# Expert stage of a fused attention and mixture-of-experts kernel: rows and intermediate rows turned by VectorE in blocks of 32x32 instead of by TensorE

**Profiler page.** How to read it: one execution, slowest core, us unless ns; L and a number is a source line. 1 busy time by engine, 2 the same in 40 slices (tenths; PEclk the granted TensorE clock), 3 DMA queues, 4 the chain that set the end, 5 groups by cost and what they waited for, 6 DMA issues and landing times.

```text
span 1319.7 us, 20850 instructions
## 1 busy us (share of the span) xinstructions
PE 1309.1 (99%) x6950; PEld 1152.3 (87%) x6950; DVE 915.5 (69%) x2165; ACT 790.5 (60%) x1777; POOL 364.5 (28%) x330
## 2 busy tenths in 40 slices
PE   8999999999999999999999999999999999999999
PEld 7997989999898999999899999988787788888887
DVE  5767869798796969888796978867649762232232
ACT  4776757677685857767585867746447652222222
POOL 6222333242332323233342423211121111111111
PEclk9999999999999999999999999999999999999999
DMA  7432303131131303113131312143729631111110
GB/s 284 156 126 75 108 26 124 29 120 49 53 112 37 111 26 122 47 54 111 37 112 40 109 45 94 39 144 73 255 89 320 241 130 40 48 40 40 47 39 27
DMA packets 61578, 124.66 MB, mean 94 GB/s; under 512 B 11848, under 2 KB 20296, under 8 KB 61360
## 3 DMA queue, kind: packets, MB, share of 16 engines
q1 hardware_dynamic: 44496, 88.98, 20.7%
q10 hardware_dynamic: 10880, 20.97, 4.6%
q0 software_dynamic: 6112, 13.56, 3.2%
HBM read 99.14 MB, written 27.08 MB: 96 GB/s over the span
## 4 chain that ended last, share of the span: by engine, by line
PE 93%; DVE 4%; ACT 1%; DMA 1%; issue 1%; ACTq 0%; SPq 0%; POOL 0%; DVEq 0%
PE h_ps L765 29%; PE y_ps L780 29%; PE y_ps L891 12%; PE h_ps L877 12%; PE pair_ps L746 4%; PE pair_ps L728 2%; PE pair_ps L885 2%; DVE weights_lo L1286 1%; PE t_ps L735 1%; DMA expert_raw<-in_w 1%; PE t_ps L863 1%; DVE products L1313 1%; ACT weights_hi L998 0%; PE h_ps L681 0%; DVE g_lo L1292 0%
## 5 line engine op out<-in xcount | busy, mean ns | idle before, releaser
L765 PE MATMUL h_ps<-rows_t_hi,weights_lo 128*128 128x384 f32 (+1 forms) x772 | 261.0, 338 | 0.2 <-DVE rows_t_lo L1246 0.2
L765 PE MATMUL h_ps<-rows_t_hi,weights_hi 128*128 128x384 f32 (+1 forms) x772 | 260.3, 337 | 0.0
L765 PE MATMUL h_ps<-rows_t_lo,weights_hi 128*128 128x384 f32 (+1 forms) x772 | 258.9, 335 | 0.0
L1313 DVE SCALAR_TENSOR_TENSOR products<-scratch,wide 128x512 f32<-128x512 f32 x297 | 241.9, 815 | 8.5
L780 PE MATMUL y_ps<-weights_hi,g_lo 128*128 128x512 f32 x576 | 229.7, 399 | 1.8 <-DVE g_lo L1292 1.7
L780 PE MATMUL y_ps<-weights_lo,g_hi 128*128 128x512 f32 x576 | 227.2, 394 | 0.0
L780 PE MATMUL y_ps<-weights_hi,g_hi 128*128 128x512 f32 x576 | 226.2, 393 | 0.0
L1073 ACT ACTIVATE scratch<-h_ps 128x384 f32<-128x384 f32 x192 | 94.5, 492 | 209.4 <-PE h_ps L765 208.0
L1292 DVE TENSOR_TENSOR g_lo<-scratch,g_hi 128x384 fp32r<-128x384 f32 x192 | 125.7, 655 | 78.6 <-ACT g_hi L998 74.2
L998 ACT ACTIVATE rows_t_hi<-pair_ps 64x256 fp32r<-64x256 f32 (+2 forms) x195 | 86.3, 442 | 116.7 <-PE pair_ps L885 113.1
L765 PEld LDWEIGHTS h_ps<-rows_t_hi,weights_lo 128*128 128x128 f32 x772 | 145.1, 188 | 12.2 <-DVE rows_t_lo L1246 4.4
(11 more groups left out here) (189 smaller groups left out, 2486.3 us busy)
## 6 DMA issues: line engine op xcount, KB each, us to landing
qk_raw<-in_qk SPq DMA_DIRECT2D x60, 512.0 KB, 3.5
expert_raw<-in_w ACTq DMA_DIRECT2D x30, 512.0 KB, 5.9
expert_raw<-in_w SPq DMA_DIRECT2D x22, 512.0 KB, 5.6
out<-scratch SPq DMA_DIRECT2D x12, 768.0 KB, 3.7
x_rows<-scratch SPq DMA_DIRECT2D x12, 768.0 KB, 5.8
v_raw<-in_v SPq DMA_DIRECT2D x66, 128.0 KB, 2.1
scratch<-in_w ACTq DMA_DIRECT2D x10, 512.0 KB, 5.6
wide<-in_w_out SPq DMA_DIRECT2D x7, 512.0 KB, 5.8
```

The lines of the kernel that those rows point to most:

```text
L765: mm = pe.matmul(h_ps[f % 2][:, begin:end], w[:, f // PAIR, kt, fs], x[:, z, kt, begin:end], start=kt == 0 and n == 0, stop=kt == KT - 1 a ...
L1313: dve.scalar_tensor_tensor(products[:, :], x2_sb[:, t, :], 1.0, gate_w[:, e, :], ALU.mult, ALU.mult, accum_out=logits[:, t, e:e + 1]).then ...
```

**Timings so far.**

- time, median of 3 runs: 1318.35 us (1317.8 to 1319.61)
- profiled execution, own time: 1321.45 us
- its span: 1319.7 us
- TensorE (PE) busy: 1309.1 us, 99%
- weight load (PEld) busy: 1152.3 us, 87%
- VectorE (DVE) busy: 915.5 us, 69%
- ScalarE (ACT) busy: 790.5 us, 60%
- GpSimd (POOL) busy: 364.5 us, 28%
- granted TensorE clock: 0.999 of full speed
- way up of the experts (L877), share of the chain: 12% of the span
- way down of the experts (L891): 12%
- transposes L885 and L863: 2% and 1%

**Reference program.**

```python
def _moe2_ref(x, w_skip, w_gate, w1, w2):        # x (4608, 512), w1 (8, 512, 1024), w2 (8, 1024, 512)
    do_compute = x @ w_skip > 0
    out = x.copy()
    xc = x[do_compute]
    logits = xc @ w_gate
    e_idx = np.argmax(logits, axis=1)
    ...                                          # gate_w: softmax of the logits at e_idx
    for e in range(E):
        mask = e_idx == e
        h = np.maximum(xc[mask] @ w1[e], 0.0)
        y[mask] = gate_w[mask, None] * (h @ w2[e])
    out[do_compute] = xc + y
    return out

def reference(q, k, v, ...):
    x = tokens(_attn_ref(q, k, v))               # attention within chunks of 64 positions
    x = _moe_ref(x, w_in, w_out, s, b)           # (s * relu(x @ w_in)**2 + b) @ w_out
    return _moe2_ref(x, w_skip, w_gate, w1, w2)
```

**Modification.** The twelve TensorE transposes of a tile are gone. Rows are gathered in quarters by four indirect DMAs, 32 tokens by four quarters to a partition group, so that VectorE's transpose of 32x32 blocks gives the turned tile; a fifth indirect DMA fetches the plain rows for the final sum. Intermediate halves are turned in 32x32 blocks by VectorE out of PSUM, written to memory, read back with the blocks on other partitions, and ReLU is applied as they are rounded. The rows of w1 and w2 are laid out to match. TensorE's order becomes: both halves of the way up of tile k+1, then the whole way down of tile k. The weight splits move to the last tile of an expert, and the rows' places and records are loaded three tiles ahead. The diff, cut to its core:

```diff
+        def by_blocks(a):
+            return a.rearrange("p b (a j) -> p a b j", j=32)
+        def in_blocks(a):
+            return a.rearrange("p (a b j) -> p a b j", a=4, j=32)
...
+            def load_places(k, row):
+                if not (isinstance(k, int) and k == 0):
+                    sp.wait_ge(places_ready, 16 * k)
+                for q in range(4):
+                    sp.dma_start(places_raw[32 * q:32 * q + 32, :, :],
+                                 table[bass.ds(row, P), :].rearrange("(a j) o -> j a o", a=4)).then_inc(places_in, 16)
+            def load_record(k, row, place=3):
+                if not (isinstance(k, int) and k < 4):
+                    sp.wait_ge(shifted, 16 * k)
+                sp.dma_start(records[:, 2 * place:2 * place + 2], table[bass.ds(row, P), :]).then_inc(record_in, 16)
+            def write_h(k, f):
+                sp.wait_ge(eh_turned, 2 * k + f + 1)
+                if not (isinstance(k, int) and k < 2):
+                    sp.wait_ge(hl_done, 2 * k)
+                elif k == 1:
+                    sp.wait_ge(hl_done, f + 1)
+                sp.dma_start(h_turned[f].rearrange("p a n -> p (a n)"), h_blocks[:, f, :]).then_inc(eh_written, 16)
+            def read_h(k, f):
+                sp.wait_ge(eh_written, 16 * (2 * k + f + 1))
+                for q in range(4):
+                    sp.dma_start(h_moved[32 * q:32 * q + 32, f, :].rearrange("i (a n) -> i a n", a=4),
+                                 h_turned[f].rearrange("(a i) q n -> q i a n", a=4)[q]).then_inc(eh_moved, 16)
...
+            final = sp.value_load(bounds[0:1, 2 * E:2 * E + 1], min_val=9, max_val=N // P + E)
+            with sp.Fori(2, final) as k:
+                row = row_of(k + 3)
+                write_h(k, 0)
+                load_places(k + 3, row)
+                read_h(k, 0)
+                write_h(k, 1)
+                read_h(k, 1)
+                load_record(k + 3, row)
+            for f in range(2):
+                write_h(final, f)
+                read_h(final, f)
...
-            def gather(count, stored):
+            def gather(count, stored=TILES):
                 pool.wait_ge(x2_stored, 32 * stored)
-                pool.wait_ge(rows_held, count)
+                pool.wait_ge(places_ready, count)
+                for a in range(4):
+                    pool.indirect_dma_start(
+                        out=x_quads[:, a * P:(a + 1) * P], out_offset=None, in_=x2_quads[0:4 * stored * TOK, :],
+                        in_offset=bass.IndirectOffsetOnAxis(ap=places[:, a:a + 1].bitcast(U32), axis=0),
+                        bounds_check=4 * stored * TOK - 1, oob_is_err=False).then_inc(gathered, 16)
+            def hold(count, stored=TILES):
+                pool.wait_ge(x2_stored, 32 * stored)
+                if isinstance(count, int) and count == 48:
+                    pool.wait_ge(record_in, 16)
+                else:
+                    pool.wait_ge(shifted, count)
                 pool.indirect_dma_start(
-                    out=x_rows, out_offset=None, in_=x2_rows[0:stored * TOK, :],
-                    in_offset=bass.IndirectOffsetOnAxis(ap=idx[:, 0:1].bitcast(U32), axis=0),
-                    bounds_check=stored * TOK - 1, oob_is_err=False).then_inc(rows_in, 16)
+                    out=x_held, out_offset=None, in_=x2_rows[0:stored * TOK, :],
+                    in_offset=bass.IndirectOffsetOnAxis(ap=records[:, 0:1].bitcast(U32), axis=0),
+                    bounds_check=stored * TOK - 1, oob_is_err=False).then_inc(held_in, 16)
...
-            with pool.Fori(64, last, 16) as count:
-                gather(count, TILES)
...
+            with pool.Fori(80, last, 16) as count:
+                gather(count)
                 scatter(count)
+                hold(count)
...
-            def turn_rows(k):
-                if isinstance(k, int) and k == 0:
-                    pe.wait_ge(route_step, ROUTE_STEPS * (TILES - 2) + RANKS_READ)
-                pe.wait_ge(rows_in, 16 * k + 16)
-                for kt in range(KT):
-                    mm = pe.transpose(t_ps[:, kt * P:(kt + 1) * P], x_rows[:, kt * P:(kt + 1) * P], ident[:, :])
...
-            def turn_h(k, f):
-                pe.wait_ge(relu_done, 2 * k + f + 1)
-                for t in range(4):
-                    mm = pe.transpose(ht_ps[f][:, t * P:(t + 1) * P], h_rows[:, t * P:(t + 1) * P], ident[:, :])
-                mm.then_inc(eh_turned, 1)
-            def down(par, ts):
-                for t in ts:
+            def both_up(k, e, par, new):
+                pe.wait_ge(xl_done, k + 1)
+                for f in range(FH):
+                    if new:
+                        weights_by(e, EXPERT_JOBS // 4 * (f + 1))
+                    pe.wait_ge(eh_turned, 2 * k + f - 1)
+                    up(k, par, f)
+            def down(k, e, par):
+                weights_by(e, EXPERT_JOBS)
+                if not (isinstance(k, int) and k < 2):
+                    pe.wait_ge(y_ready, 16 * k + 48)
+                HH, HL = (h_split(w, k) for w in (TH, TL))
+                for t in range(ET):
+                    if t % 4 == 0:
+                        pe.wait_ge(hl_done, 2 * k + t // 4 + 1)
                     for n, (h, w) in enumerate(((HL, W2H), (HH, W2L), (HH, W2H))):
-                        mm = pe.matmul(y_ps[0][:, :], h[:, t, :], w[par][:, t, :],
+                        mm = pe.matmul(y_bank(k)[:, :], h[:, t, :], w[par][:, t, :],
                                        start=t == 0 and n == 0, stop=t == ET - 1 and n == 2)
-                if ET - 1 in ts:
-                    mm.then_inc(ey_done, 1)
...
+            up(0, 1, 1, range(1, KT))
+            both_up(1, 1, 0, True)
+            down(0, 0, 1)
+            pe.wait_ge(route_step, ROUTE_STEPS * (TILES - 1) + RANKS_READ)
+            down(1, 1, 0)
+            both_up(2, 0, 1, False)
...
                     with pe.Fori(lo, last) as k:
-                        expert_tile(k, e, par, par)
-                if more:
-                    expert_tile(last, e, par, 1 - par, more)
-                else:
-                    last_tile(last, e, par, 1 - par)
+                        both_up(k + 1, e, par, False)
+                        down(k, e, par)
+                if e + 1 < E:
+                    both_up(last + 1, e + 1, 1 - par, True)
+                down(last, e, par)
...
             def hi_of_x(k):
                 act.wait_ge(rows_turned, k + 1)
-                keep(XH.rearrange("p k n -> p (k n)"), t_ps[:, :]).then_inc(xh_done, 1)
-            def copy_next(k):
-                if not (isinstance(k, int) and k == 1):
-                    act.wait_ge(rows_taken, k)
-                keep(x_next, x_rows).then_inc(next_copied, 1)
-            def relu2(k, f):
-                act.wait_ge(eh_done, 2 * k + f + 1)
-                act.activation(h_rows, h_ps[f][:, :], ACT.Relu).then_inc(relu_done, 1)
+                if not (isinstance(k, int) and k < 4):
...
             def hi_of_h(k, f):
...
-                keep(HH[:, 4 * f:4 * f + 4, :].rearrange("p t n -> p (t n)"), ht_ps[f][:, :]).then_inc(hh_done, 1)
...
+                if f == 0 and not (isinstance(k, int) and k < 2):
+                    act.wait_ge(ey_done, k)
+                act.wait_ge(eh_moved, 64 * (2 * k + f + 1))
+                act.activation(by_blocks(h_split(TH, k)[:, 4 * f:4 * f + 4, :]), in_blocks(h_moved[:, f, :]),
+                               ACT.Relu).then_inc(hh_done, 1)
...
+            def expert_tile(k, e, last):
+                for f in range(FH):
+                    hi_of_h(k, f)
+                w2_jobs, w1_jobs = next_jobs(e) if last else ([], [])
+                jobs = w2_jobs + w1_jobs
+                for n, (expert, j) in enumerate(jobs):
+                    if n == len(w2_jobs):
+                        hi_of_x(k + 2)
+                    split2(expert, 1 - expert % 2, j)
+                    if n >= LAG:
+                        load_behind(*jobs[n - LAG])
+                if not w1_jobs and not (last and e == E - 1):
+                    hi_of_x(k + 2)
+                for job in jobs[-LAG:]:
+                    load_behind(*job)
...
+            def turn_rows(k):
+                if not (isinstance(k, int) and k == 0):
+                    dve.wait_ge(xl_done, k)
+                dve.wait_ge(gathered, 64 * k + 64)
+                dve.transpose(x_turned, x_quads).then_inc(rows_turned, 1)
             def lo_of_x(k):
                 dve.wait_ge(xh_done, k + 1)
-                dve.tensor_tensor(XL.rearrange("p k n -> p (k n)"), t_ps[:, :],
-                                  XH.rearrange("p k n -> p (k n)").bitcast(F32), ALU.subtract).then_inc(xl_done, 1)
+                dve.tensor_tensor(by_blocks(x_split(TL, k)), in_blocks(x_turned), by_blocks(x_split(TH, k)).bitcast(F32),
+                                  ALU.subtract).then_inc(xl_done, 1)
+            def turn_h(k, f):
+                dve.wait_ge(eh_done, 2 * k + f + 1)
```

(120 more changed lines are left out.)

359 lines of the change are left out of this document (141 added, 218 removed).

**Effect.** The edit cost 8.2% of the run time.

| | before | after |
|---|---|---|
| time, median | 1318.07 us (1317.06 to 1319.61) | 1427.53 us (1425.12 to 1430.87) |
| ratio after / before | | 1.0824, interval 1.0805 to 1.0843 |
| span of the profiled execution | 1319.7 us | 1424.2 us |
| end of the final sum of the 2nd expert tile | 969.8 us | 994.1 us |
| of the 12th | 1096.6 us | 1180.6 us |

The last three lines are ends of VectorE's final sum of a tile (L1453 before, L1482 after), read from the timeline. Together 103.8 us of the 104.5 us by which the spans differ.

What follows compares the result with a forecast made beforehand. The prediction took TensorE to bound the expert stage: 40 us to be had from transposes, less 12, 9 and 3 us paid back, about 16 us gained, giving 1302 us, range 1284 to 1327.

Steps and rivals of the forecast that it cites:

- 30 tiles: Expert stage: the ReLU runs 61 times, two halves a tile, so about 30 tiles; 30 x 1.32 gives 40 us at most.
- the head: First two tiles: only 5.5 us each to hide the trip, VectorE busy in the last token tile's routing; 9 us lost.
- the three sets of transposes: Expert stage, on TensorE: three sets a tile, 0.44 us each, about 1.3 us of a 12.3 us period, taken off TensorE.
- VectorE's passes: Expert stage: VectorE's passes grow to about 6 us a tile, which fits.
- In a plain tile the trip is hidden: Intermediate half's way through memory: near 9 us with passes, barely hidden as the way down starts 11 us after the way up.
- The price of the last tile of an expert: Eight weight splits on VectorE and 4 MB of weights sharing DMA engines: about 2 us for six experts, 12 us.
- The last tile: End of the expert stage: the last tile's rounding waits for the tile before, 3 us lost.
- The strongest way to the other side: Small 512-byte pieces and the loads stretch the trip to 13 us; each tile stalls 2 us, time about 1338 us.

**Why the prediction was wrong: it priced the trip by its landings and left out the queue it stands in.**

The forecast was 1302 us (1284 to 1327), faster; measured were 1427.5 us against 1318.1. The main cause is the trip of the intermediate halves through memory. With the trip left out and all else kept the kernel took 1316.6 us, so the trip costs 111 us, in two ways: SyncE's in-order queue made it a ring longer than TensorE's work, and during the weight loads its writes landed late beside the 512 KB loads.

Below, the stage's 30 tiles are taken in three parts: the first two (the head), the ten after them, in which nearly all weights load, and the last 18 (plain tiles).

**What held.** TensorE bounded the stage before, the three sets of transposes lay on its path, and a tile's four blocks take 11 us without them: with both writes issued before the reads, plain tiles finished every 10.88 us, against 12.3 before. There were 30 tiles, as counted, and VectorE's passes did fit (busy for 5.8 us of 10.88). But the gain of 1.3 us a tile came in the plain tiles alone: even without the trip the ten tiles took 129.5 us against 126.8 before, and the whole kernel was 0.35% faster, not the forecast 1.2%.

**"In a plain tile the trip is hidden" failed.** The forecast set 9 us of latency against 11 us of TensorE work. Most plain tiles took 12.9 us, 13.3 on average. Latency was not the measure; the ring was. SyncE issues four loads of row numbers for a later tile (1.9 us with gaps, while the first half's write lands) and four reads of 0.4 us each. It waits 2.2 us for the second half's write to land and issues four more reads, the last of which lands after 2.6 us. ScalarE's rounding and VectorE's rests follow, and only then is the next tile's half turned and written, as one set of buffers serves all tiles. Over one plain tile (13.1 us) the chain of waits in the profile has no TensorE step in it. Moving the second write ahead of the first read and the loads of row numbers behind the reads, with not a byte less moved, took the kernel from 1427.5 to 1365.2 us; in the profiled executions 43 of 58 us came back in the 18 plain tiles. The Trainium skill, in "DMA: Bandwidth & Descriptors" (section on the anatomy of one DMA, which is written for GpSimd's path), says that a wait on a semaphore is made by the issuing sequencer, not by the DMA engines; by that, a read waiting for its write blocks all that stands behind it, and the trace agrees (four reads behind a 2.2 us landing).

**The price of the last tile of an expert (2 us each, 12 us in sum) was mis-sized.** The ten tiles in which weights load took 186.5 us instead of 126.8: 60 us lost, and the 13 us of saved transposes that the forecast's sum counts for them did not come either. The forecast named the shared DMA engines but worked out only VectorE's splits. With the splits cut to a sixteenth these tiles took 177.3 us; with the loads cut to a sixteenth of their bytes 141.9 us, and writes that had taken 4 to 10 us landed in 2.2 (median). With small loads and both writes first they took 131.0 us, and the kernel 1320.2 us. So cutting the loads' bytes gives back 45 of the 60 us, cutting the splits 9; the parts overlap, since the new order alone gives back 17. That the loads hurt only together with the trip is shown by the run without it, 129.5 us with all loads whole. In this stage of the kernel before, the DMA engines already moved 204 GB/s at a busy share of 0.60; the trip adds 1 MB a tile. The forecast took its landings of 2.8 and 3.4 us from 1040 to 1320 us, where only 11 of ScalarE's 40 weight loads were issued. The Trainium skill, in "DMA: Bandwidth & Descriptors" (section on queues, rings and completion order), says that SyncE's and ScalarE's queues run on the same 16 engines, each taking turns between queues; the slow writes beside ScalarE's loads (4.2 to 10.3 us) agree with it.

**The head (9 us foreseen) cost 24 us**, most of it without the trip: with the trip left out the second tile's final sum still came 19.6 us late, and with the quarter gathers alone (TensorE turning the halves, no trip) 18.8 us. These are single executions, good to about 3 us: a step just ahead of the head came between 944.6 and 947.7 us in kernels that are alike up to there. VectorE forms the fourth tile's rest before it sums the second tile, and TensorE's new order puts both halves of the fourth tile's way up before the third tile's way down; without the trip TensorE stood for 6.3 us until 988.9 us waiting for that rest. The rows of these tiles hang on a chain: records landing (7.5 us), row numbers (3.1), the gathers one after another on GpSimd (1.3 us each with gaps, the last landing after 3.2), and on VectorE eight loads of loop bounds in 5.1 us. The forecast looked for the first tiles' cost in the trip. Reordering this chain moved the second sum 8 us ahead and took the kernel with the quarter gathers alone from 1328.4 to 1322.0 us. What is left was not taken apart.

**The last tile (3 us foreseen) was not borne out:** its sum came 13.0 us after the one before, against 9.6 in the old kernel, but that is the ring's period; with both writes first it was 9.5 us.

**The strongest way to the other side was nearly right in one number by luck, and too small.** It said that pieces of 512 bytes and the loads would stretch the trip to 13 us, so that each tile stalls 2 us over TensorE's 11, 1338 us in all. Plain tiles did take 12.9 us, but with landings of 2.2 and 2.6 us, which nothing had stretched; the queue's ring made the period. In the ten tiles, where writes were stretched, a tile took 18.7 us, a stall of nearly 8 us.

The idle time also costs clock: TensorE's granted clock, 1.00 in 980 to 1100 us before, was 0.84 there after, so that some products ran at the lower of its two levels. What one wait costs in this way can be read in the run without the trip: after the wait of 6.3 us the next 24 products took 7.5 us instead of 5.44. How much of the whole loss is this and how much the waits themselves was not taken apart.

Put to use, the causes give a faster kernel: TensorE's turning for the experts whose tiles meet the weight loads, the trip with both writes first for the last two experts, the head's chain reordered and the bounds loaded one at a time took 1306.1 us, a ratio of 0.9905 (0.9891 to 0.9919). That choice of experts rests on this input's routing, in which the last two hold 18 of 30 tiles; with an even routing the gain was not tried.

**What to carry to other kernels.**

A latency fits behind other work only if the loop it stands in is no longer than the period of the bounding engine. Write down that ring (issue, wait in the in-order queue, landing, passes, the buffer that is freed) and compare its length, not the transfer's, with the period. Issue all writes before the first read that waits on one. Before bytes are added to a stage, look at how busy the DMA engines are in just that stage, take the price of a landing from there, and place the traffic where they are less busy.

**What the runs showed of the hardware.**

- A DMA issue occupied SyncE's queue for 0.43 us (64 KB in pieces of 512 bytes). Sixteen transfers of 16 KB in a row, SBUF to SBUF, occupied ScalarE's queue for 0.61 us each and SyncE's for 0.59. Putting sixteen of these in place of one write and four reads a half made plain tiles 17.8 us long.
- VectorE's transpose of 32x32 blocks over 128x512 took 0.71 us out of PSUM and 0.67 us in SBUF, as much as its other passes over 128x512 (0.69); four passes of 128x128 took 0.90 us together.
- Loading one loop bound into a register took VectorE about 0.5 us, 0.65 with gaps; ten in a row took 6.5 us, and spreading them gave back about 5 us.
- A 256 KB write landed in 2.2 us in plain tiles (DMA engines busy to 0.48, the trip itself included) and in 4 to 10 us where it held the chain beside 512 KB loads.
- After a wait of 6.3 us TensorE's next 24 products took 7.5 us instead of 5.44; the first of them lasted 0.63 us each at the lower clock, against 0.39 at the higher one.
